# A fused attention, gated MLP and expert attention in float32 halves: order of the low parts, and value tiles negated instead of differenced in the first batch

**Profile.** The page is one execution under the profiler, slowest core; times in us unless marked ns, Lnnn a source line. Parts: engine busy times, 40 slices in busy tenths (PEclk is TensorE's granted clock), DMA queues, the critical chain, the costliest instruction groups (busy, mean ns, idle before and its releaser), DMA issues.

```text
span 494.2 us, 10632 instructions
## 1 busy us (share of the span) xinstructions
PE 474.0 (96%) x3794; PEld 404.1 (82%) x3794; DVE 320.9 (65%) x1247; ACT 271.7 (55%) x822; POOL 213.6 (43%) x378
## 2 busy tenths in 40 slices
PE   8689989999999999999999999999999999999996
PEld 5457989899776789999776779999876779999874
DVE  6886875257778855437778865436777975335783
ACT  5667563246676744235666654335666663335663
POOL 4494628222344526742253525760443442461431
PEclk9999999999999999999999999999999999999999
DMA  7927520003201073002311063001311000000111
GB/s 235 320 55 217 201 86 0 1 2 76 91 22 44 2 197 91 1 1 48 109 34 44 1 184 106 0 2 40 95 44 56 1 1 2 0 2 8 42 43 54
DMA packets 33512, 31.64 MB, mean 64 GB/s; under 512 B 6002, under 2 KB 24434, under 8 KB 33460
## 3 DMA queue, kind: packets, MB, share of 16 engines
q1 hardware_dynamic: 33460, 30.97, 20.6%
HBM read 23.88 MB, written 4.72 MB: 58 GB/s over the span
## 4 chain that ended last, share of the span: by engine, by line
PE 73%; DVE 14%; ACT 7%; issue 3%; POOL 2%; DVEq 0%; POOLq 0%
PE bank L1385 16%; PE bank L1387 15%; PE bank L1386 15%; PE bank L1372 6%; PE bank L1450 6%; ACT p L825 4%; PE bank L1412 3%; DVE ring L936 3%; PE bank L1614 3%; PE bank L1629 2%; PE bank L1651 2%; DVE p L1170 2%; PE bank L1391 2%; PE bank L1392 1%; POOL ring L542 1%
## 5 line engine op out<-in xcount | busy, mean ns | idle before, releaser
L542 POOL TENSOR_SCALAR ring<-ring,r 128x128 f32<-128x128 f32 x144 | 62.4, 447 | 80.1 <-DVE r L956 79.8
L628 POOL TENSOR_SCALAR p<-p,r,wgt 128x128 f32<-128x128 f32 (+3 forms) x64 | 38.6, 616 | 92.9 <-DVE wgt_last L1217 49.9
L656 ACT ACTIVATE ring<-ring,neg 128x128 f32<-128x128 f32 x144 | 56.7, 396 | 23.9 <-DVE ring L947 19.4
L825 ACT ACTIVATE p<-p,neg 128x128 f32<-128x128 f32 (+4 forms) x72 | 41.7, 580 | 31.9 <-DVE neg L1170 31.9
L936 DVE CUSTOM_DVE_ANT_0 ring<-bank,bias 128x256 f32<-128x256 f32 (+1 forms) x128 | 43.7, 385 | 6.1 <-PE bank L1372 5.6
L1372 PE MATMUL bank<-k,q 64*128 64x256 f32 (+2 forms) x320 | 39.0, 372 | 2.8 <-DVE neg L936 2.8
L592 POOL TENSOR_TENSOR g_lo<-uT,g_hi 128x288 fp32r<-128x288 f32 x32 | 26.8, 862 | 32.1 <-ACT g_hi L791 32.1
L1385 PE MATMUL bank<-g_hi,w_c_hi 128*128 128x288 f32 x128 | 38.3, 299 | 2.1 <-DVE k_lo L1273 2.1
L1385 PE MATMUL bank<-w_spatial_hi,vn_hi 128*128 128x288 f32 x128 | 37.9, 296 | 2.3 <-DVE uT L1149 2.3
L1385 PE MATMUL bank<-x_hi,w_in_hi 128*128 128x288 f32 x128 | 38.2, 298 | 0.0
L1387 PE MATMUL bank<-x_hi,w_in_lo 128*128 128x288 f32 x128 | 37.7, 294 | 0.0
(11 more groups left out here) (193 smaller groups left out, 1447.7 us busy)
## 6 DMA issues: line engine op xcount, KB each, us to landing
v_in<-v SPq DMA_DIRECT2D x16, 256.0 KB, 3.9
out<-o_sb SPq DMA_DIRECT2D x16, 256.0 KB, 2.0
q<-qT SPq DMA_DIRECT2D x15, 256.0 KB, 4.5
k<-kT SPq DMA_DIRECT2D x15, 256.0 KB, 4.8
v_minus_v_of_tile_above<-v SPq DMA_DIRECT2D x9, 256.0 KB, 3.9
w_in_raw<-w_in SPq DMA_DIRECT2D x4, 512.0 KB, 5.7
w_cat_raw<-wcat SPq DMA_DIRECT2D x1, 1544.0 KB, 7.1
w_spatial_raw<-wsT SPq DMA_DIRECT2D x1, 1152.0 KB, 8.6
```

The source lines that it names most:

```text
L542: last = nc.gpsimd.tensor_scalar(p, p, r1[:, i % 2, h:h + 1], 0.0, ALU.mult, ALU.add)
L628: nc.gpsimd.tensor_scalar(p, p, r3[:, i % 2, e:e + 1], by, ALU.mult, ALU.mult).then_inc(s3_sd, 1)
L656: nc.scalar.activation(x, x, ACT.Exp, bias=neg1[:, u % SLOTS1:u % SLOTS1 + 1], scale=-1.0, accum_out=sum1[:, i % 2, h:h + 1]).then_inc(s1_ ...
L825: nc.scalar.activation(p, p, ACT.Exp, bias=neg3[:, w % 4:w % 4 + 1], scale=-1.0, accum_out=sum3[:, i % 2, es[0]:es[0] + 1]).then_inc(s3_ex, 1)
```

**Old kernel.**

| | before |
|---|---|
| time, median of 3 | 496.91 us (495.17 to 497.12) |
| profiled execution: time, span | 496.05 us, 494.2 us |
| TensorE (PE) busy | 474.0 us, 96% |
| VectorE (DVE) busy | 320.9 us, 65% |
| ScalarE (ACT) busy | 271.7 us, 55% |
| GpSimd (POOL) busy | 213.6 us, 43% |
| 20 to 30 us: PE, DVE, ACT, POOL busy | 7.56, 8.79, 7.36, 6.82 us of 10 |
| 70 to 80 us: PE, DVE busy | 7.72, 9.05 us of 10 |
| granted TensorE clock | full speed in all 40 slices |

**Task.**

```python
scores = scale * q @ k.T + slopes * -abs(rel)            # 8 heads of 64, 0 <= rel < 128
x = softmax(scores) @ v
u, v = split(relu(x @ w_in))                             # 512 -> 2 x 512
v_s = w_spatial @ ((v - mu) / sqrt(var + 1e-6)) + b_spatial
x = (u * v_s) @ w_out                                    # 512 -> 512
logits = x @ w_gate                                      # top 2 of 4 experts, softmax w
for e in range(4):
    q, k, v = x @ wq[e], x @ wk[e], x @ wv[e]            # 64 wide
    out += w[e] * (causal_softmax(q @ k.T / 8) @ v) @ wo[e]
```

**Change tried.** In the first batch ScalarE writes the negated value tile into `v_step`, and TensorE applies three products: the tile above with P, the own tile with masked P, and the negated tile above with masked P. GpSimd's differences and its clearing of the masks leave it; ScalarE clears the masks at the start. The low parts of the fold's weights on VectorE are spread between the gated products, in the order in which TensorE uses them (queries' and keys' columns, `w_out`, values' columns), and GpSimd's low parts of the gated values wait for all twelve. In every batch, the high and low part of query/key product 4 go ahead of two exponentials and a reciprocal, the rounding of stage 3's first output tile goes between two exponentials, and one join and one copy move in VectorE's order.

```diff
         s_vz0 = sem("v_step_zero_rows")
+        s_mz = sem("causal_masks_zero")
         s_warm = sem("warm_operand_zero")
...
         s1_h2 = sem("s1_pt_second_copied")
+        s_vneg = sem("v_negated")
         s_diag, s_vd, s1_cb = sem("diagonal_mask_ready"), sem("v_steps"), sem("s1_blocks_joined")
...
                                                  pattern=[[-1, P]], channel_multiplier=1))
-                    link(nc.gpsimd.memset(masks[:], 0.0))
+                    pool.wait_ge(s_mz, 1)
                     link(nc.gpsimd.tensor_copy(masks[:, 512 + LAST + 512 - P:512 + LAST + 512], causal[:]))
...
-            def first_v_step(t):
-                pool.wait_ge(s_v_in[t - 1], 16)
-                pool.wait_ge(s_v_in[t], 16)
-                r = rows(t)
-                nc.gpsimd.tensor_tensor(v_step[0:r, t - 1], v_in[0:r, t], v_in[0:r, t - 1], ALU.subtract).then_inc(s_vd, 1)
-
             def v_steps(b):
...
                     nc.gpsimd.tensor_tensor(at, at, above, ALU.subtract).then_inc(s_vd, 1)
-                    pool.wait_ge(s_vd, (NT - 1) * b + n + 1)
+                    pool.wait_ge(s_vd, (NT - 1) * (b - 1) + n + 1)
...
                             scale1(b, g)
-                        if first and g < NG1 and g % 4 == 1:
-                            first_v_step(g // 4)
                     if first and m in TABLES_AT:
...
                     v_steps(b + 1)
+                if first:
+                    pool.wait_ge(s_fsl, 3 * KT)
                 for i in range(8):
...
             act.wait_ge(s_warm, 1)
-            nc.scalar.copy(v_step[LAST:P, NT - 2], pt_hi[LAST:P, 0, 0:D].bitcast(F32).unsqueeze(1).to_broadcast([P - LAST, H, D])
+            nc.scalar.copy(v_in[LAST:P, NT - 1], pt_hi[LAST:P, 0, 0:D].bitcast(F32).unsqueeze(1).to_broadcast([P - LAST, H, D])
                            ).then_inc(s_vz0, 1)
+            nc.scalar.copy(masks[:].rearrange("p (a c) -> p a c", c=LAST),
+                           pt_hi[:, 0, 0:LAST].bitcast(F32).unsqueeze(1).to_broadcast([P, 1024 // LAST + 1, LAST])).then_inc(s_mz, 1)
             exp1(0, 0)
...
                     nc.scalar.copy(x_hi[:, :, tok(ORDER1[i])], xt_of(i)).then_inc(s1_xh, 1)
+
+                def negate_v(t):
+                    act.wait_ge(s_v_in[t], 16)
+                    nc.scalar.activation(v_step[:, t], v_in[:, t], ACT.Copy, scale=-1.0).then_inc(s_vneg, 1)
...
                         exp1(b, NG1 - 1)
+                    if first and m % 2 and m < ND1 - 1:
+                        negate_v(m // 2)
                     for half, at in W_IN_AT.items():
...
                         nc.scalar.copy(wcat_qk_hi[:, d, :], wcat_raw[:, d, 0:CUT]).then_inc(s_fsh, 1)
+                    act.wait_ge(s_woT, 16)
+                    for d in range(KT):
+                        nc.scalar.copy(woT_hi[:, d, :], woT_raw[:, d, :]).then_inc(s_fsh, 1)
                     act.wait_ge(s1_vll, 1)
...
                         nc.scalar.copy(wcat_v_hi[:, d, :], wcat_raw[:, d, CUT:CW]).then_inc(s_fsh, 1)
-                    act.wait_ge(s_woT, 16)
-                    for d in range(KT):
-                        nc.scalar.copy(woT_hi[:, d, :], woT_raw[:, d, :]).then_inc(s_fsh, 1)
                 for i in range(8):
...
                 exp_logits(0)
+                high_qk(4)
                 exp3(0)
                 exp3(1)
-                high_qk(4)
                 exp3(2)
...
                 for m in range(ND3):
-                    for i in range(NT - 2):
+                    for i in range(1, NT - 2):
                         if m == DEND3[i] + 1:
...
                     for w in units3(m):
+                        if w == 2 * E + 1:
+                            high_z(0)
                         exp3(w)
...
                     if m == 0 and not first:
+                        copy_pt1_second(0)
+                        join1(b, 5)
                         reciprocal1(b, 3)
-                    if m == 0 and not first:
-                        copy_pt1_second(0)
                         reciprocal1(b, 4)
...
                     nc.vector.memset(v3[LAST:P, AT3[NT - 1]], 0.0).then_inc(s_vz3, 1)
+                def low_w_qk(d):
+                    dve.wait_ge(s_fsh, d + 1)
+                    nc.vector.tensor_tensor(wcat_lo[:, d, 0:CUT], wcat_raw[:, d, 0:CUT], wcat_qk_hi[:, d, :].bitcast(F32),
+                                            ALU.subtract).then_inc(s_fsl, 1)
+
+                def low_w_outT(d):
+                    dve.wait_ge(s_fsh, KT + d + 1)
+                    nc.vector.tensor_tensor(woT_lo[:, d, :], woT_raw[:, d, :], woT_hi[:, d, :].bitcast(F32),
+                                            ALU.subtract).then_inc(s_fsl, 1)
+
+                def low_w_v(d):
+                    dve.wait_ge(s_fsh, 2 * KT + d + 1)
+                    nc.vector.tensor_tensor(wcat_lo[:, d, CUT:CW], wcat_raw[:, d, CUT:CW], wcat_v_hi[:, d, :].bitcast(F32),
+                                            ALU.subtract).then_inc(s_fsl, 1)
+
                 if first:
-                    for d in range(KT):
-                        dve.wait_ge(s_fsh, d + 1)
-                        nc.vector.tensor_tensor(wcat_lo[:, d, 0:CUT], wcat_raw[:, d, 0:CUT], wcat_qk_hi[:, d, :].bitcast(F32),
-                                                ALU.subtract).then_inc(s_fsl, 1)
-                    for d in range(KT):
-                        dve.wait_ge(s_fsh, KT + d + 1)
-                        nc.vector.tensor_tensor(wcat_lo[:, d, CUT:CW], wcat_raw[:, d, CUT:CW], wcat_v_hi[:, d, :].bitcast(F32),
-                                                ALU.subtract).then_inc(s_fsl, 1)
+                    low_w_qk(0)
+                    low_w_qk(1)
                 for i in range(8):
...
                     c = slice(HALF * a, HALF * a + HALF)
-                    if first and i >= 4:
-                        d = i - 4
-                        dve.wait_ge(s_fsh, 2 * KT + d + 1)
-                        nc.vector.tensor_tensor(woT_lo[:, d, :], woT_raw[:, d, :], woT_hi[:, d, :].bitcast(F32),
-                                                ALU.subtract).then_inc(s_fsl, 1)
+                    if first and i == 4:
+                        low_w_qk(2)
+                        low_w_qk(3)
+                        low_w_outT(0)
+                    if first and i == 5:
+                        low_w_outT(1)
+                        low_w_outT(2)
+                    if first and i == 6:
+                        low_w_outT(3)
+                        low_w_v(0)
+                    if first and i == 7:
+                        low_w_v(1)
+                        low_w_v(2)
                     dve.wait_ge(s2_sm, 8 * b + i + 1)
...
                 if first:
-
+                    low_w_v(3)
                     for j, (t, c0, c1) in enumerate(FOLD):
...
                     max3(w)
+                low_qk(4)
                 reciprocal3(0)
-                low_qk(4)
                 reciprocal3(1)
...
                     bias1(b + 1, 5)
-                    join1(b + 1, 5)
...
-                pe.wait_ge(s_fsl, 3 * KT)
                 for j, (t, c0, c1) in enumerate(FOLD):
...
                         pe.wait_ge(s2_g, 8)
+                        pe.wait_ge(s_fsl, 3 * KT)
                     for d in range(KT):
+                        if j == 0:
+                            pe.wait_ge(s_fsl, KT + d + 1)
                         hi = wcat_v_hi[:, d, :] if c0 else wcat_qk_hi[:, d, :]
...
                         if qb:
-                            pe.wait_ge(s_vd, (NT - 1) * b + (qb if first else NT - 1))
+                            if first:
+                                pe.wait_ge(s_v_in[qb], 16)
+                                pe.wait_ge(s_vneg, qb)
+                            else:
+                                pe.wait_ge(s_vd, (NT - 1) * b)
                         if first and qb == NT - 1:
...
                             pe.wait_ge(s1_h2, ND1 * b + m + 1)
+                        if first:
+                            product(g, v_in[:, qb], 1, False, False)
                         product(g, v_step[:, qb - 1], 1, False, True)
```

**Effect.** The edit saved 1.1% of the run time.

The changed kernel took 490.61 us (median of 4 runs, 489.82 to 491.86) against 496.76 us (495.17 to 497.12): ratio 0.9885, with an interval of 0.9855 to 0.9914. That is 6.2 us by the medians, and 5.7 us by the ratio, which is formed from the means (4.3 to 7.2 us by its interval). Run once more in the first set of experiments it took 490.22 us against 496.64 us, ratio 0.9869 (0.9854 to 0.9884).

The account below looks back on a forecast made before the run. TensorE, busy 96% of the span, was taken to set the time, so only its waits and added work counted. 2.3 + 1.5 + 2.0 - 2.4 = 3.4 us, plus a few tenths, took 496.91 to 493.3 us, range 490.8 to 496.2.

Parts of the forecast that it names:

- TensorE's wait of 2.3 us for the first gated product: First batch, fold: with two low parts left ahead on VectorE, the whole wait goes, minus 2.3 us.
- the keys' low part: All four batches: most of TensorE's 2.1 us of waits for it goes, minus 1.5 us.
- the first output tile: Second layer: its earlier rounding gives a few tenths of a us more.
- the way to a slower kernel: Value work costs 3.7 us, GpSimd's side wins nothing, exponentials wait 0.7 us per batch: 501 us; slower by over 0.5%: 0.05.
- GpSimd's relief: First attention: value difference (1.25 us) and mask clearing (1.01 us) leave GpSimd, minus 2.0 us.
- the third product: First batch's values: 0.53 us per full step; three full, two half steps plus 2.1 us, earlier steps plus 0.3.
- VectorE might hold the rest back: First attention: VectorE, busy 8.8 of 10 us, may not let all of the minus 2.0 us through.
- GpSimd's wait for the fold's low parts: First batch: GpSimd's low parts of the gated values start later but are read only after the fold, zero.

**Why the prediction was right in its direction and short in its size.**

The forecast was 493.3 us, faster by 3.6 us, with a range from 490.8 to 496.2 us; the median came out at 490.61 us, a little under the range, against 496.76 us before (by the ratio 0.9885 and the 496.91 us that the forecast started from it is 491.2 us, just inside). The parts add up: the new order of the fold's low parts alone took 3.4 us off, the moves in every batch alone 2.6 us, and the first attention's change alone 0.0 us (ratio 1.0004, interval 0.999 to 1.0017).

**The main cause, the fold's low parts** (those of the weights into which `w_out` is folded once, in the first batch). The prediction said that TensorE's wait of 2.3 us for the first gated product would go, because six of eight low parts no longer stand ahead of it on VectorE. That held: the product starts at 71.1 us instead of 74.0, and the stretch of the spatial products went from 23.98 to 21.46 us. The size was short, because the term counted only the idle time. Behind that idle time the granted clock fell to 0.50 in two of the three traces of kernels that kept it, which made the same stretch 25.5 us, 1.5 us longer, and 15 of 17 runs of the kernel before showed a mean clock below full. The profile that the prediction was made from was one of the few executions without it. With eight useless matmuls in the gap, and nothing else, the kernel before went from 496.82 to 495.66 us (ratio 0.9987, interval 0.9975 to 0.9999). So the term was not 2.3 us: with the new order alone 3.4 us were measured between the medians, of which 2.5 us stand in the trace; the rest is put down to the clock, whose fall costs 1.5 us in the executions that have it.

**The moves in every batch.** The prediction gave 1.5 us to the keys' low part and a few tenths to the first output tile. The sum, about 1.8 us, was 0.8 us short, and the two shares were the wrong way round. With the fold's order in place, the output tile's earlier rounding alone brought 2.3 us between the traces (482.2 to 479.9 us from the first transposes on), and the keys' low part alone 0.6 us (to 481.6 us). The output tile's wait was taken from TensorE's idle time; from the start of the last scores to the start of the output product it was 0.64 us in the second batch, and became 0.17 us, while only 0.31 us showed as idle. The keys' low part did remove its wait, by 0.68 us at that point of the second batch, but 0.51 us came back at once, in part as a new wait of 0.23 us for the last queries' low part on VectorE. That is what the prediction named as the way to a slower kernel, exponentials put behind the rounding and missed later; it assumed a new wait of 0.7 us in each batch, and it was smaller than the gain.

**The first attention.** The prediction had minus 2.0 us for GpSimd's relief and plus 2.4 us for the third product: plus 0.4 us. Measured is 0.0, so the sum was near because both terms were too large, which is luck. TensorE's seventh pair of transposes came 1.36 us earlier, and the added products took it back, at 0.40 to 0.44 us for a full step (1.46 against 1.02 to 1.06 us) and 0.24 us for a half step; two full steps and two half ones lay where TensorE is the limit, and not three and two. The 1.25 us of the difference and 1.01 us of the masks did not add up: with the masks alone off GpSimd the seventh transposes already started as early as with both (27.12 us after the first ones, against 27.10). That VectorE might hold the rest back is what the prediction had said, and in the chain after the change the stretch from 24 to 30 us, where GpSimd had been, is VectorE's.

**What the negated tiles are good for** the prediction did not see. With the masks off GpSimd and all differences left there, GpSimd's difference of tile 4 starts with VectorE's masked product and stretches it from 0.72 to 1.83 us, and TensorE waits. Negating avoids that, at the price of the third product. Giving only tile 3 its difference back shortens the first attention by 0.85 us, from 48.65 to 47.80 us.

**GpSimd's wait for the fold's low parts** was put down as zero, and is: with GpSimd's low parts let go at once the stretches are the same to 0.03 us, though a low part on VectorE takes up to 1.29 us instead of 0.69. The time was 491.29 us, with a late start of the clock in its trace.

What stays open: why four of twelve runs with the idle matmuls still had a lower mean clock, how the last 0.9 us of the fold's 3.4 us divide between the clock and the varying start, and why differences for tiles 1, 3 and 4 gave a seventh pair of transposes at 27.72 us when all four, with the masks alone moved, gave 27.12. In the trace with the masks alone, whose first attention was 0.3 us shorter, the granted clock was also at 0.50 to 0.77 from 18 to 26 us, so the 0.3 us may be too small.

**What to carry to other kernels.**

A gap of TensorE can cost more than its length: look at the granted clock behind it in several executions, since one profile may be the lucky one, and when the gap cannot be closed try idle matmuls in it. What a wait is worth is read from start to start of the instructions on both sides, and a gain counts only where the next wait does not take it back, so follow the offset of the same blocks through both traces. Before traces are compared, subtract a start that varies by itself, which here was larger than most of the effects. Where the start moves, look at the distance between the starts of equal matmuls: it shows the clock where the profile has no record of it.

**What the runs showed of the hardware.**

- After 2.3 us in which TensorE stood, its granted clock went to 0.50 (1.2 GHz) in one slice of 2 us and was at 0.71 and 0.93 in the slices before and behind it; another trace was alike (0.52 and 0.62), and a third kept 1.00 with the same gap. Cost: 1.5 us.
- VectorE's product of two SBUF tiles, 128x512, took 0.72 us alone and 1.83 us when it started 0.01 us before GpSimd's subtraction (1.28 us); when it started 0.03 us before it in another trace, VectorE took 0.69 us and GpSimd 1.79 us.
- The first ten microseconds scatter by up to 2.1 us between executions. Five matmuls on zeros took 1.47 us in one, 0.22 to 0.24 us from start to start, and 2.43 us in another, 0.427 us from start to start. The clock's record begins at full speed at 6.4 us in the first and at 10.4 us in the second, and the first transposes follow at 8.8 and 10.6 us.
